# Linear attention ahead of two expert layers: scores on eight TensorE tiles, and router products among the opening's work

## The edit

Scores: each product of 128 keys by 128 queries becomes four products of 32 keys (COLUMN_TILES), each only from the first query on that may see one of its keys; with the two halves of the partitions that makes eight tiles. The keys of even pairs stay in reverse order of time, those of odd pairs are now in forward order, so that the long and the short products change places from pair to pair; scan, mask, whole decay and the layout of k and v on the host follow. The part of a bank that no product writes any more holds what was there before, and the mask makes it zero.

Opening: two of the four router pieces move out of step 0 in between the transposes of the opening, in place of keep_warm products; the other two both stand at k = 0. The remaining keep_warm products write every half of the four score banks once. The loads of wr and wo_turned come ahead of the load of unit 2. k-hat of unit 0 is made by VectorE and not GpSimd, and the copy of the first state by ScalarE and not VectorE.

```diff
--- before.py
+++ after.py
@@ -47,7 +47,7 @@
 assert KINDS.startswith("W" * FIRST_SLOTS) and FIRST_SLOTS == 3
 
 
-WIDTHS = dict(ident=P, causal=P, before=P, ones=P, iota=P, expert=EXPERTS, expert_next=EXPERTS,
+WIDTHS = dict(ident=P, causal=2 * P, before=P, ones=P, iota=P, expert=EXPERTS, expert_next=EXPERTS,
               owed=UNITS, column=COLS + 1, restart=EXPERTS * EARLY, place=SLOTS, minus_half=1, eps=1, fold=2 * EXPERTS)
 OFFSET, _at = {}, 0
 for _name, _w in WIDTHS.items():
@@ -70,7 +70,7 @@
     row, col = np.arange(P)[:, None], np.arange(P)[None, :]
     put("ident", row == col)
 
-    put("causal", P - 1 - row <= col)
+    put("causal", np.concatenate([P - 1 - row <= col, row <= col], axis=1))
     put("before", row < col)
     put("ones", 1.0)
     put("iota", col)
@@ -383,7 +383,8 @@
             return {k: (units_ahead(i)[n], stage) for n, ks in enumerate(at) for stage, k in enumerate(ks)}
 
         STAGES = [stages(i) for i in range(STEPS - 1)] + [{}]
-        ROUTER_AT = {0: (0, 1), 1: (2, 3)}
+        EARLY_ROUTER = (0, 1)
+        ROUTER_AT = {0: (2, 3)}
         FOLD_AT = 3
         ROUTER_SPLIT_AT = 6
         EARLY_PIECES = 2
@@ -416,10 +417,12 @@
             pe.wait_ge(khat_ready, u + 1)
             pe.wait_ge(qhat_ready, u + 1)
             for pr in range(PAIRS):
-                for half in range(2):
-                    lo, hi = 64 * half, 64 * half + HD
-                    mm = pe.matmul(to[half][:, P * pr:P * pr + P], khat[lo:hi, s, pr, :],
-                                   qhat[lo:hi, s, pr, :], start=True, stop=True)
+                for keys in COLUMN_TILES:
+                    seen = keys.start if pr % 2 else P - keys.stop
+                    for half in range(2):
+                        lo, hi = 64 * half, 64 * half + HD
+                        mm = pe.matmul(to[half][keys, P * pr + seen:P * pr + P], khat[lo:hi, s, pr, keys],
+                                       qhat[lo:hi, s, pr, seen:], start=True, stop=True)
             mm.then_inc(scores_ready, 1)
 
         def pe_turn_k(pe, b, c, to=tr_b):
@@ -487,8 +490,6 @@
                 mm = pe.transpose(to[:, P * k:P * k + P], xn[:, P * k:P * k + P], ident)
             mm.then_inc(xt_ready, 1)
 
-        WARMING = 6
-
         def turned_at(n):
 
             return turned_too[:, n - 1, :, :] if n else y1[:, :, 0:DM]
@@ -539,8 +540,6 @@
                                            start=(kc == 0 and n == 0), stop=(kc == KC - 1 and n == 2))
                     mm.then_inc(ready, 1)
                 if first and k in ROUTER_AT:
-                    if k == 0:
-                        pe.wait_ge(wr_in, 16)
                     for n in ROUTER_AT[k]:
                         pe_router(pe, n)
                 if first and k == FOLD_AT:
@@ -589,6 +588,15 @@
                 act.wait_ge(kt_ready, st(b, c))
                 act.activation(kt[:, :, :], of[:, :].rearrange("p (a t) -> p a t", a=PAIRS),
                                ACT.Copy).then_inc(kt_copied, 1)
+
+        def act_first_state(act):
+
+            act.wait_ge(u_ready, 1)
+            for half in range(2):
+                r, e = slice(64 * half, 64 * half + HD), slice(HD * half, HD * (half + 1))
+                ins = act.activation(state[r, :, e], u_b[r, 0:PAIRS * 2 * HD].rearrange("p (a e) -> p a e", a=PAIRS)[:, :, e],
+                                     ACT.Copy)
+            ins.then_inc(state_ready, 1)
 
         def act_squares(act, b, c, of=y_b, spoiled=xn[:, :]):
 
@@ -683,6 +691,9 @@
                     act_y1(act, i, t)
 
 
+        def two_pairs(of, s):
+            return of[:, s, :, :].rearrange("p (x a) t -> p x (a t)", a=2)
+
         def dve_rest(dve, b, c):
 
             s, u = c % 2, un(b, c)
@@ -695,16 +706,18 @@
                 dve.wait_ge(kt_ready, st(b, c - 2) if c >= 2 else (CHUNKS - 1) * b)
             if not isinstance(u, int) or (u >= 2 and c - 2 != 0):
                 dve.wait_ge(sprime_ready, (CHUNKS - 1) * b + (-1, 0, 0, 1, 2, 3)[c])
-            dve.memset(khat[:, s, :, 0:1], 1.0).then_inc(one_set, 1)
+            dve.memset(two_pairs(khat, s)[:, :, 0:2 * P:2 * P - 1], 1.0).then_inc(one_set, 1)
             for pr in range(PAIRS):
                 a = unit_at(b, c)[:, pr, 2, P - 1:0:-1]
-                ins = dve.tensor_tensor_scan(khat[:, s, pr, 1:P], a, a, 1.0, ALU.mult, ALU.bypass)
+                later = khat[:, s, pr, P - 2::-1] if pr % 2 else khat[:, s, pr, 1:P]
+                ins = dve.tensor_tensor_scan(later, a, a, 1.0, ALU.mult, ALU.bypass)
             ins.then_inc(rest_done, 1)
 
         def dve_whole(dve, b, c):
             s, u = c % 2, un(b, c)
             dve.wait_ge(rest_done, u + 1)
-            dve.tensor_tensor(whole[:, s, :], khat[:, s, :, P - 1], unit_at(b, c)[:, :, 2, 0], ALU.mult)\
+            dve.tensor_tensor(whole[:, s, :].rearrange("p (x a) -> p x a", a=2), two_pairs(khat, s)[:, :, P - 1:P + 1],
+                              unit_at(b, c)[:, :, 2, 0].rearrange("p (x a) -> p x a", a=2), ALU.mult)\
                .then_inc(whole_ready, 1)
             dve.wait_ge(whole_ready, u + 1)
             dve.reciprocal(inv_whole[:, s, :], whole[:, s, :]).then_inc(inv_ready, 1)
@@ -722,8 +735,9 @@
 
             dve.wait_ge(scores_ready, un(b, c) + 1)
             for half in range(2):
-                dve.tensor_tensor(to[:, half, :, :], of[half][:, :].rearrange("p (a t) -> p a t", a=PAIRS),
-                                  const("causal").unsqueeze(1).broadcast_to([P, PAIRS, P]), ALU.mult)\
+                dve.tensor_tensor(to[:, half, :, :].rearrange("p (x a) t -> p x a t", a=2), of[half][:, :].rearrange("p (x a t) -> p x a t", a=2, t=P),
+                                  const("causal").rearrange("p (a t) -> p a t", a=2).unsqueeze(1)
+                                  .broadcast_to([P, PAIRS // 2, 2, P]), ALU.mult)\
                    .then_inc(masked_ready, 1)
 
         def dve_state(dve, b, c):
@@ -884,12 +898,15 @@
             eng.tensor_tensor(qhat[:, s, :, :], unit_at(b, c)[:, :, 0, :], qhat[:, s, :, :], ALU.mult)\
                .then_inc(qhat_ready, 1)
 
+        def khat_of(eng, b, c):
+            s = c % 2
+            eng.tensor_tensor(khat[:, s, :, :], unit_at(b, c)[:, :, 1, :], khat[:, s, :, :], ALU.mult)\
+               .then_inc(khat_ready, 1)
+
         def pool_hats(pool, b, c, q_too=True):
 
-            u, s = un(b, c), c % 2
-            pool.wait_ge(decay_done, u + 1)
-            pool.tensor_tensor(khat[:, s, :, :], unit_at(b, c)[:, :, 1, :], khat[:, s, :, :], ALU.mult)\
-                .then_inc(khat_ready, 1)
+            pool.wait_ge(decay_done, un(b, c) + 1)
+            khat_of(pool, b, c)
             if q_too:
                 qhat_of(pool, b, c)
 
@@ -1042,14 +1059,15 @@
                 load_values(sp, 0, 1)
                 load_piece(0)
                 load_piece(1)
-                sp.wait_ge(scores_ready, 1)
-                load_unit(sp, 0, 2)
                 sp.dma_start(wr_sb[:, :, :], wr).then_inc(wr_in, 16)
                 sp.wait_ge(zeroed, 1)
                 sp.dma_start(x1_rows[TOKENS:TOKENS + 1, :], zeros[0:1, 0:ROW]).then_inc(zero_row_stored, 16)
                 for n in range(OUT_PIECES):
                     load_turned(n)
+                sp.wait_ge(scores_ready, 1)
+                load_qka(sp, 0, 2)
                 load_piece(2)
+                load_values(sp, 0, 2)
                 load_piece(3)
 
                 def sp_step(i, h):
@@ -1100,6 +1118,7 @@
                 act.wait_ge(qka_in[0], 16)
                 act.dma_start(rms_sb[:, :], rms.broadcast_to([P, DM])).then_inc(rms_in, 16)
                 act_kt(act, 0, 0, early_tr_b)
+                act_first_state(act)
                 act_piece(act, 0)
                 act_kt(act, 0, 1, early_tr_b)
                 act_squares(act, 0, 0)
@@ -1108,6 +1127,8 @@
                 act_squares(act, 0, 1, second_y_b, sig[:, 0, 0:DM])
                 act_xhi(act, 0, 0, early_xt_b)
                 act_xhi(act, 0, 1, early_xt_b)
+                for n in EARLY_ROUTER:
+                    act_router(act, n)
                 steps(act, lambda i, h: act_step(act, i, h))
 
 
@@ -1196,31 +1217,34 @@
             def _(pe):
 
 
-                def keep_warm(products, of, to):
-
-                    for _ in range(products):
-                        pe.matmul(to[:, 0:2 * P], of[0], of[1], start=True, stop=True)
+                def keep_warm(of, *to):
+
+                    for bank_of, half in to:
+                        pe.matmul(bank_of[:, 2 * P * half:2 * P * (half + 1)], of[0], of[1], start=True, stop=True)
+
+                def halves(*banks):
+                    return [(b, half) for b in banks for half in range(2)]
 
                 alphas = (unit[:, 0, 0, 2, :], unit[:, 0, 0:2, 2, :])
                 squares = (ident, con[:, 0:2 * P])
                 pe.wait_ge(alpha_in[0], 16)
-                keep_warm(WARMING, alphas, bank[0])
```

(32 more changed lines are left out.)

## The computation

```python
def _attn_ref(q, k, v, alpha):          # (4, 8, 768, 48) each; alpha in 0.8 to 1.0
    for t in range(S):
        state = alpha[:, :, t, :, None] * state + np.einsum('bhd,bhe->bhde', k[:, :, t], v[:, :, t])
        y[:, :, t] = np.einsum('bhd,bhde->bhe', q[:, :, t], state)

def _moe_ref(x, w_gate, w_val, w_out, rms_g):     # x (3072, 384), inner width 1536
    xn = x / np.sqrt(np.mean(x * x, axis=-1, keepdims=True) + 1e-06) * rms_g
    g = xn @ w_gate
    return g * (1.0 / (1.0 + np.exp(-g))) * (xn @ w_val) @ w_out

def _moe2_ref(x, w_gate, w_output_gate, w1, w2):  # 8 experts of width 1024, each token goes to one
    logits = x @ w_gate
    e_idx = np.argmax(logits, axis=1)
    gate_w = softmax(logits)[np.arange(N), e_idx]
    eom = 1.0 / (1.0 + np.exp(-(x @ w_output_gate)))
    for e in range(E):
        mask = e_idx == e
        out[mask] = gate_w[mask, None] * eom[mask, e, None] * (np.maximum(x[mask] @ w1[e], 0.0) @ w2[e])

# reference: y of the attention -> _moe_ref -> _moe2_ref
```

## The kernel as it stood

| | |
|---|---|
| median of three runs | 869.41 us (868.83 to 872.48) |
| the profiled execution | 871.99 us |
| its span | 870.2 us |
| PE busy | 856.7 us (98% of the span) |
| PEld (weight loads) busy | 827.0 us |
| DVE busy | 527.4 us |
| ACT busy | 325.0 us |
| POOL busy | 281.5 us |
| mean granted TensorE clock | 0.995 |

### Its profile

The page is one execution under the profiler, slowest core; times in us unless marked ns, Lnnn a source line. Parts: engine busy times, 40 slices in busy tenths (PEclk is TensorE's granted clock), DMA queues, the critical chain, the costliest instruction groups (busy, mean ns, idle before and its releaser), DMA issues.

```text
span 870.2 us, 19304 instructions
## 1 busy us (share of the span) xinstructions
PE 856.7 (98%) x8260; PEld 827.0 (95%) x8260; DVE 527.4 (61%) x1100; ACT 325.0 (37%) x567; POOL 281.5 (32%) x291
## 2 busy tenths in 40 slices
PE   7999999999999999999999999999999999999997
PEld 6799999999999999999999999999999999999997
DVE  6785728456346437428607507649777867768762
ACT  3453313223123213213303312246366646555732
POOL 3362425334315315404504402330233324232301
PEclk9999999999999999999999999999999999999999
DMA  7841212203103102202201000094566757666720
GB/s 267 339 130 46 68 44 75 83 11 101 47 10 110 47 1 84 83 1 76 74 18 38 2 1 28 11 413 144 210 260 273 288 202 306 243 269 239 316 89 23
DMA packets 24567, 110.32 MB, mean 127 GB/s; under 512 B 3528, under 2 KB 12380, under 8 KB 19618
## 3 DMA queue, kind: packets, MB, share of 16 engines
q1 hardware_dynamic: 20370, 98.06, 30.6%
q0 software_dynamic: 3968, 10.84, 3.3%
q10 hardware_dynamic: 144, 0.20, 0.1%
HBM read 99.62 MB, written 10.83 MB: 127 GB/s over the span
## 4 chain that ended last, share of the span: by engine, by line
PE 81%; DMA 1%; issue 1%; DVE 1%; POOL 0%; ACT 0%; POOLq 0%
PE bank L538 28%; PE bank L1337 15%; PE bank L577 14%; PE bank L1294 12%; PE bank L1313 3%; PE bank L421 2%; PE bank L469 1%; PE bank L1274 1%; PE bank L464 1%; DMA rows<-x_rows,row_token 1%; PE bank L429 1%; PE bank L450 1%; PE bank L1322 1%; PE bank L487 1%; PE bank L1260 0%
## 5 line engine op out<-in xcount | busy, mean ns | idle before, releaser
L538 PE MATMUL bank<-xnt_hi,wgv_hi 128*128 128x384 f32 (+1 forms) x648 | 212.4, 328 | 1.2 <-DVE h L844 0.6
L538 PE MATMUL bank<-xnt_hi,wgv_lo 128*128 128x384 f32 (+1 forms) x648 | 206.5, 319 | 0.0
L538 PE MATMUL bank<-xnt_lo,wgv_hi 128*128 128x384 f32 (+1 forms) x648 | 206.1, 318 | 0.0
L928 POOL TENSOR_TENSOR hid_lo<-h,hid_hi 128x384 fp32r<-128x384 f32 (+1 forms) x108 | 104.4, 970 | 291.7 <-ACT hid_hi L651 291.7
L838 DVE TENSOR_TENSOR sig<-bank,sig 128x384 f32<-128x384 f32 (+1 forms) x108 | 54.8, 508 | 171.0 <-ACT sig L655 168.0
L538 PEld LDWEIGHTS bank<-xnt_hi,wgv_hi 128*128 128x128 f32 x648 | 123.0, 190 | 5.5 <-issue 1.2
L538 PEld LDWEIGHTS bank<-xnt_lo,wgv_hi 128*128 128x128 f32 x648 | 123.0, 190 | 0.0
L538 PEld LDWEIGHTS bank<-xnt_hi,wgv_lo 128*128 128x128 f32 x648 | 122.9, 190 | 0.0
L1701 POOL DMA_INDIRECT out<-ey,row_token x31 | 42.2, 1360 | 206.0 <-DVE ey L1619 194.3
L655 ACT ACTIVATE sig<-bank 128x384 f32<-128x384 f32 (+1 forms) x108 | 49.3, 456 | 152.0 <-PE bank L538 151.8
L577 PE MATMUL bank<-wo_hi,hid_hi 128*128 128x400 f32 x288 | 99.7, 346 | 0.4 <-POOL hid_lo L928 0.2
(11 more groups left out here) (208 smaller groups left out, 1586.0 us busy)
## 6 DMA issues: line engine op xcount, KB each, us to landing
w_raw<-w SPq DMA_DIRECT2D x38, 1536.0 KB, 9.2
unit<-qka SPq DMA_DIRECT2D x22, 768.0 KB, 4.4
x_rows<-y SPq DMA_DIRECT2D x24, 192.5 KB, 2.7
vals<-v SPq DMA_DIRECT2D x24, 192.0 KB, 2.8
turned_too<-wo_turned SPq DMA_DIRECT2D x3, 576.0 KB, 7.4
landing<-wg SPq DMA_DIRECT2D x2, 768.0 KB, 10.3
landing<-wv SPq DMA_DIRECT2D x2, 768.0 KB, 10.2
land_d<-wo SPq DMA_DIRECT2D x2, 576.0 KB, 3.9
```

Of the source, the lines that this page charges most:

```text
L538: mm = pe.matmul(gv_bank(k)[w][:, cols], wp[:, w, k, kc, :], xp[:, h, kc, cols], start=(kc == 0 and n == 0), stop=(kc == KC - 1 and n == 2))
L928: pool.tensor_tensor(hidden(hid_lo, i)[:, k, cols], h32[:, k % 2, cols], hidden(hid_hi, i)[:, k, cols].bitcast(F32), ALU.subtract)\
```

## A guess before measuring

TensorE was taken to bound the kernel; scores 6.6, router 1.5 and opening 1.4 us sum to 9.5 us, cut to 8.6 us for the longer instruction stream, giving 860.8 us, range 857.0 to 866.5.

## Timing with the edit

Change in run time: -0.32%.

| | median us | runs | ratio to before, 95% interval |
|---|---|---|---|
| before | 871.42 | 20 | |
| changed | 867.93 | 20 | 0.9968 [0.996, 0.9976] |

By the ratio that is 2.8 us of 871.4; the medians of these twenty runs each lie 3.5 us apart, and the text goes by the ratio. The 869.4 us that the forecast starts from is the median of three runs of the kernel before. The profiled execution of the changed kernel spans 866.1 us against 870.2 us.

The account below looks back on a forecast made before the run.

Parts of the forecast that it names:

- TensorE bounds the kernel: Whole kernel: TensorE busy 98% of the span at full granted clock, so shortening its queue shortens the kernel.
- A unit's scores fall from 1.09 to 0.79 us: Scores products, 22 units behind the opening: 64 records on eight tiles save 0.3 us a unit, 6.6 us.
- the array's share: Scores of one unit: 320 columns instead of 512 need 0.68 us if all eight tiles run side by side.
- the 11 ns between records on four tiles: Scores of one unit: records following one another in 11 ns would put 64 at about 0.70 us.
- Two router pieces less in step 0: Router: two of four pieces, six records of 490 ns each, move into waits of the opening, 1.5 us less.
- The opening ends 1.4 us sooner: Opening: k-hat on VectorE, state copy on ScalarE, no filler ahead of transposes; start about 24.1 for 25.55 us.
- A little is lost to the longer stream: All units: 48 more records and loads per unit lower the saving from 9.5 to 8.6 us.
- The earlier wo_turned lands before the pieces want it: Opening: the earlier wo_turned loads should land before the router pieces want them; no separate saving given.
- The strongest way to the other side: Scores: 25 ns issue per short record, 0.5 us more per unit, about 878 us; slower at all 0.05.
- the missing fillers: Opening: fillers, 2 us each at 20.00 and 22.16 us ahead of the xn transposes, go or shrink; within the 1.4 us.

## Review

### Why the forecast was wrong: the scores' extra instructions ran the opening dry

**The main cause.** The change was forecast to save 8.6 us, from 869.4 to 860.8 us, in a range of 857.0 to 866.5 us; it saved 2.8 us and took 867.93 us. Most of what is missing was lost in the opening, which ended 4.80 us later and not 1.4 us sooner, because TensorE waited there for its own instructions. Making the scores as 64 records a unit instead of 16 puts 96 more product records, each with a weight load, ahead of the end of the opening. TensorE's stream comes in packets of 16 KB, one for each 127 product records with their loads, and in the changed kernel it stood still behind product records 222 and 349 for 1.42 and 4.60 us, in the middle of runs of products, with nothing awaited that the profile shows; before, only the first of these places fell in the opening, with a gap of 0.75 us. The first product of the first step began at 30.35 us instead of 25.55 us. With the scores of units 0 and 1 alone put back to 128 by 128 products it began at 27.31 us, with one gap of 2.75 us, and the kernel ran at 0.9929 [0.9901, 0.9957] of before instead of 0.9968 [0.996, 0.9976]. With 46 small products that nobody reads added to that kernel there were two gaps again, behind the same records 222 and 349 (2.94 and 2.96 us), step 0 began at 32.16 us and the ratio was 0.9986 [0.9977, 0.9996]. That shows the length of the stream as the cause, and not the shape of the tiles.

**The second cause, smaller.** The earlier loads of wr and wo_turned keep the DMA engines full (405 to 414 GB/s from 14 to 24 us, against 232 and 312 before), and the instruction packet comes later among them. Four kernels with the changed opening, idle time on issue in all:

| | early loads | loads as before |
|---|---|---|
| tiled scores in units 0 and 1 | 6.0 us | 3.8 us |
| wide scores in units 0 and 1 | 2.75 us | 0.84 us |

The tiles add about 3.1 us (3.3 and 3.0), the early loads about 2.1 us (2.2 and 1.9); they add up. Full DMA engines are not needed for a gap, though: with only the scores changed and all else as before the second gap was 1.86 us, with the DMA engines at a share of 0.05 ahead of its packet. But late loads cost a wait for wo_turned instead (2.58 us with tiles, 1.93 and 1.45 us without), so that moving them back gave nothing that the intervals tell apart: 0.995 [0.9929, 0.9972] with tiles, 0.9938 [0.9918, 0.9959] for 0.9929 [0.9901, 0.9957] with wide scores in units 0 and 1.

What asks for a packet, and when, no profile row shows. But in all eight kernels the packet for which TensorE waits behind record 222 began to pass only after TensorE had come to record 95, and the one for record 349 only after record 222: one packet's length ahead. From record 222 to the second packet it took 1.2 us in the two kernels whose DMA engines were nearly idle then (tiled scores, loads as before: shares of 0.05 and 0.06), and 3.2 to 3.9 us in the six others (shares of 0.87 to 1.04). From record 95 to the first packet it was 3.6 to 3.9 us with tiled scores or the small products in the opening, 2.3 us with wide scores and early loads, and 0.4 and 0.6 us with wide scores and loads as before. After the packet's end it took another 1.2 to 1.5 us until TensorE went on. So even with nearly idle DMA engines 3.7 and 3.95 us passed from record 222 until TensorE went on behind record 349, and the 127 small records between them lasted 1.8 us (17.55 to 19.37 us in the changed kernel): it had to stand still. It fits that the late loads left the first gap as it was (1.70 us for 1.42 us): the tiled kernels come to record 95 at 11.5 to 12 us, when other loads fill the DMA engines in either order (395 and 396 GB/s up to the packet). That the packet is held up in the queues of the DMA engines is inferred from these distances and from its passing between 18 and 19 us instead of 16 and 17 us when only the loads changed.

Step by step:

- *TensorE bounds the kernel, and what shortens its queue counts in full.* Right. From the first step to the seventh each unit took 0.217 us less, and nothing of it was given back between them: 4.34 us in 20 units.
- *A unit's scores fall from 1.09 to 0.79 us, 0.3 us less, 6.6 us in all.* The mechanism was right, the saving too large. They took 0.87 us: 64 records at 13.6 ns, not 12.3 ns. At 0.22 us in 22 units this is 4.8 us, 1.8 us short. Neither the array's share (0.68 us for 320 columns of 512) nor the 11 ns between records on four tiles was reached; which of the number of records and the uneven columns holds it back was not separated.
- *Two router pieces less in step 0, 1.5 us.* Right, if anything low: against the kernel with the tiled scores alone, step 0 up to its first product with w_out took 37.43 us instead of 39.41 us, 2.0 us less. (The rows of before give 3.1 us for the 24 records, where the forecast has 3.0 us.) In the opening the pieces stood in idle time: with wide scores there, TensorE still waited 1.03 and 0.40 us for VectorE behind them.
- *The opening ends 1.4 us sooner, at about 24.1 us.* This is the step that failed: it ended 4.80 us later, at 30.35 us. The terms themselves were there. k-hat of unit 0 took 0.68 us on VectorE instead of 1.74 us on GpSimd, its scores began at 9.02 instead of 9.44 us and those of unit 1 at 14.12 instead of 14.61 us. All of it went into y of unit 1, which ends when the last instruction packet lets it: from the end of the last gap to the first product of step 0 it took 6.67 us before (18.88 to 25.55), 6.38 us in the changed kernel and 6.71 us with wide scores in units 0 and 1 (5.90 to 7.97 us in the other kernels, the longest with a wait for wo_turned in it). Nor was the supply of instructions the only thing against this step: with wide scores in units 0 and 1 and the loads as before the gap was 0.84 us, as short as before the change, and step 0 still began at 26.63 us, 1.08 us later than before, as the pieces waited 1.93 and 1.45 us for wo_turned. The forecast did not read the 0.75 us of idle time on issue in the trace of before as a sign that the instruction stream, not data, was the limit there. With wide scores everywhere step 0 began at 27.31 us, 1.76 us later than before, and reached its first product with w_out at 64.95 us, 0.25 us sooner than before: the two pieces taken out of step 0 paid for the late start and left little. That kernel ran at 0.9979 [0.9968, 0.999].
- *A little is lost to the longer stream, 0.9 us over all units.* Right in kind, wrong in place and size. Behind 35 us the changed kernel has no idle time on issue of 0.3 us or more ahead of a product; wide products of 256 to 400 columns stand between the small ones, and the 127 records from 349 to 476 last 15.6 us. The loss was all in the opening, where small products follow each other at 11 to 14 ns. It need not end there: with only the loads put back one more gap of 0.70 us stood at 42.88 us, again 1.4 us behind the end of a packet, and single gaps of 0.33 to 0.72 us on issue stood between 146 and 150 us in three kernels (this one, the one with the tiled scores alone and the one with wide scores everywhere), with no packet just ahead of them and no cause found.
- *The earlier wo_turned lands before the pieces want it.* Right, and beside the point: its first part was issued at 7.93 us, landed 10.2 us later, at 18.1 us, and was wanted at 25.9 us. What cost, as far as inferred above, was that it shares the DMA engines with the instruction packets.
- *The strongest way to the other side: 25 ns a record.* Did not happen, 13.6 ns; the danger was in the supply of the instructions and not in their issue.

The clock was a follower. It fell in the idle time ahead of 23.97 us, at 22.2 us, and stood at half (1.2 GHz) until 32.4 us; three transposes took 0.90 us for 0.49 us. With wide scores in units 0 and 1 it stood at half only from 20.7 to 24.1 us (a mean of 0.67 from 19 to 24 us, 0.98 from 24 to 29 us). Its price and the gain of the missing fillers nearly cancel there: from the end of the gap y of unit 1 took 1.96 us (20.60 to 22.56) for 1.12 us before (18.88 to 20.00), and from its end to step 0 it took 4.75 us for 5.55 us. Nor did it lengthen step 0, which took 37.43 us up to its first product with w_out in the changed kernel and 37.40 us with wide scores in units 0 and 1, where the clock was full by then.

### What to carry to other kernels

Splitting a product into many small ones pays where wide products stand around them, and has to be priced apart where the program has only small ones: count the products and loads up to the end of such a stretch and see how many packets of the instruction stream end in it, here one for each 127 product records with their loads. The first place has to be read from a trace, since the records leave out waits. Idle time on "issue" in the middle of a run of small products, here 0.75 us, was the sign that the instruction stream is the limit there; data made ready sooner then bought nothing, and early bulk loads made it worse. Here the tiles belong in every unit but the first two.

### What the hardware showed that was not expected

- Gaps stood behind the same product records in all eight kernels that were profiled, whatever work those were: 221 or 222 in each, and 349 in the four whose stream reaches it in the opening. Each gap ended 1.2 to 1.5 us after a packet of 16384 bytes on the instruction queue had landed.
- Among full DMA engines that packet of 16 KB passed some 2 us later, and the gap grew by as much (0.84 to 2.75 us with wide scores in the first two units, 2.13 to 4.60 us with tiled ones).
- Eight tiles of 48x32 in float32, 32 to 128 columns each, follow one another in 13.6 ns a record.
- The Trainium skill, "TensorEngine Tiling (Array Packing)", section "Key Properties", says that a change of the tiling mode drains TensorE. The 0.87 us of a unit's scores contain the change out of the eight tiles, and no run here shows its share. The change into them stands ahead: the last wide product before the scores holds TensorE for 0.27 us (388.84 to 389.11) where its like hold it for 0.17 us, and it does the same ahead of the scores of the kernel before (389.29 to 389.56).
